# A fused delta-rule attention and two expert layers: the first pass written out, its steps in another order, its x split in three parts

**Profiler page.** How to read it: one execution, slowest core, us unless ns; L and a number is a source line. 1 busy time by engine, 2 the same in 40 slices (tenths; PEclk the granted TensorE clock), 3 DMA queues, 4 the chain that set the end, 5 groups by cost and what they waited for, 6 DMA issues and landing times.

```text
span 914.1 us, 26166 instructions
## 1 busy us (share of the span) xinstructions
PE 836.3 (91%) x10528; PEld 740.9 (81%) x10529; DVE 568.3 (62%) x1598; ACT 352.1 (39%) x613; POOL 86.3 (9%) x100
## 2 busy tenths in 40 slices
PE   3664799999999999999999999999979999999993
PEld 3564688889888888788888888789868989999893
DVE  5968896888678877787688843344743333333342
ACT  4463246443644354345534433424412222222231
POOL 1000000000020001000010001010121221212211
PEclk9785799999999999999999999999999999999997
DMA  8942572167116532484144314246151111111104
GB/s 121 307 106 46 96 150 70 48 124 135 41 47 119 120 62 41 80 147 79 29 85 97 77 35 88 57 84 204 35 167 51 36 51 35 43 43 40 46 19 148
DMA packets 148679, 77.94 MB, mean 85 GB/s; under 512 B 112864, under 2 KB 144608, under 8 KB 148192
## 3 DMA queue, kind: packets, MB, share of 16 engines
q1 hardware_dynamic: 143632, 66.59, 33.8%
q0 software_dynamic: 4096, 9.48, 3.4%
q10 hardware_dynamic: 848, 0.39, 0.2%
HBM read 59.30 MB, written 13.21 MB: 79 GB/s over the span
## 4 chain that ended last, share of the span: by engine, by line
PE 77%; DVE 9%; ACT 5%; issue 3%; DMA 2%; SPq 1%; ACTq 1%; POOL 0%; DVEq 0%; POOLq 0%
PE bank L560 20%; PE bank L541 19%; PE bank L627 11%; PE bank L652 10%; PE bank L637 2%; PE bank L411 2%; ACT gram_d L1079 2%; PE bank L462 2%; DVE inv_t L1450 1%; DVE inv_tmp L1444 1%; PE bank L442 1%; PE bank L473 1%; PE bank L522 1%; PE bank L490 1%; SPq L820 1%
## 5 line engine op out<-in xcount | busy, mean ns | idle before, releaser
L560 PE MATMUL bank<-wo_hi,g_hi 128*128 128x392 f32 x384 | 136.1, 354 | 1.9 <-DVE g_lo L1534 1.9
L560 PE MATMUL bank<-wo_lo,g_hi 128*128 128x392 f32 x384 | 131.4, 342 | 1.9 <-issue 1.9
L541 PE MATMUL bank<-x_hi,wi_hi 128*128 128x512 f32 x288 | 119.8, 416 | 12.6 <-DVE x_lo L1525 11.9
L560 PE MATMUL bank<-wo_hi,g_lo 128*128 128x392 f32 x384 | 131.1, 342 | 0.0
L1529 DVE SCALAR_TENSOR_TENSOR g_raw<-g_raw 128x512 f32<-128x512 f32 x96 | 66.1, 689 | 86.8 <-ACT g_raw L1152 83.5
L1152 ACT ACTIVATE g_raw<-bank 128x512 f32<-128x512 f32 x96 | 57.4, 597 | 158.4 <-PE bank L541 158.2
L541 PE MATMUL bank<-x_hi,wi_lo 128*128 128x512 f32 x288 | 114.4, 397 | 0.0
L541 PE MATMUL bank<-x_lo,wi_hi 128*128 128x512 f32 x288 | 114.4, 397 | 0.0
L1159 ACT ACTIVATE g_hi<-g_raw 128x512 fp32r<-128x512 f32 x96 | 60.8, 633 | 98.0 <-DVE g_raw L1529 98.0
L1534 DVE TENSOR_TENSOR g_lo<-g_raw,g_hi 128x512 fp32r<-128x512 f32 x96 | 66.1, 689 | 31.4 <-ACT g_hi L1159 30.1
L560 PEld LDWEIGHTS bank<-wo_hi,g_hi 128*128 128x128 f32 x384 | 72.2, 188 | 7.1 <-issue 3.1
(11 more groups left out here) (215 smaller groups left out, 1453.1 us busy)
## 6 DMA issues: line engine op xcount, KB each, us to landing
wo_lo<-wo_lo_d SPq DMA_DIRECT2D x80, 196.0 KB, 2.6
w_raw<-in_moe_w SPq DMA_DIRECT2D x4, 1536.0 KB, 7.8
x_rows<-stage SPq DMA_DIRECT2D x24, 192.5 KB
kq_in_rows<-in_k SPq DMA_DIRECT2D x6, 768.0 KB, 7.0
k_raw<-in_k SPq DMA_DIRECT2D x24, 192.0 KB, 4.2
vals<-in_v SPq DMA_DIRECT2D x48, 96.0 KB, 2.8
kq_in_rows<-in_q SPq DMA_DIRECT2D x6, 768.0 KB, 7.1
x_raw<-y_t SPq DMA_DIRECT2D x33, 96.0 KB, 2.4
```

The costliest lines, as they stand in the source:

```text
L541: mm = pe.matmul(bank[0][:], a[:, m, P * f:P * f + P], x[:, m, :], start=(m == 0 and x is x_hi and a is wi_hi), stop=(m == KT - 1 and a is ...
L560: mm = pe.matmul(acc[i][:, 0:DX], g[f % 2][:, P * i:P * i + P], w, start=(f == 0 and k == 0), stop=(f == FT - 1 and k == 2))
```

**Old kernel.**

| | us |
|---|---|
| median of 3 runs | 918.47 |
| lowest, highest | 916.96, 920.52 |
| the profiled execution | 915.83 |
| its span | 914.1 |
| TensorE busy | 836.3 (91%) |
| VectorE busy | 568.3 (62%) |
| ScalarE busy | 352.1 (39%) |

**Task.**

```python
# q, k, v: (4, 8, 768, 48), beta: (4, 8, 768)
k_n = k / (norm(k, axis=-1) + 1e-06)
state = zeros(B, H, 48, 48)
for t in range(768):
    y[:, :, t] = q[:, :, t] @ state
    v_old = k_n[:, :, t] @ state
    state += beta[:, :, t] * outer(k_n[:, :, t], v[:, :, t] - v_old)
x = y.transpose(0, 2, 1, 3).reshape(3072, 384)
h = x @ w_in                      # (384, 2048)
x = maximum(0.01 * h, h) @ w_out  # (2048, 384)
logits = x @ w_gate + modality_bias[modality_id]      # 8 experts
e_idx = argmax(logits); gate_w = softmax(logits)[e_idx]
for e in range(8):
    m = e_idx == e
    out[m] = gate_w[m] * (maximum(x[m] @ w1[e], 0) @ w2[e])   # 384 -> 1024 -> 384
```

**Modification.** The slots of `n = -2` and `n = -1` are gone from TensorE, ScalarE and VectorE: their steps are written out one after another, and the first step after them is slot 0 of pass 0. SyncE keeps its slots. The order of the steps differs: set 0's first query products stand among the gate weights, ahead of the merges; set 1's key products stand behind the updates and state sum of set 0; all of set 1's queries and their products stand ahead of the first up step. x of set 0 is split per block of 128 rows, each part with its own semaphores, and the first up step waits per part. At the start of pass 0, nine of the 31 inverse steps of set 1 are done instead of 14, and slots 0 to 3 hold the others. Some products have other PSUM banks.

```diff
-INV_FIRST = {-2: {13: (0, 12), 14: (12, 24), 15: (24, INV)}, -1: {10: (0, 5), 12: (5, 8), 13: (8, 10), 14: (10, 12), 15: (12, 14)},
-             0: {0: (14, 18), 1: (18, 22), 2: (22, 26), 3: (26, INV)}}
+INV_FIRST = {0: (9, 14), 1: (14, 20), 2: (20, 26), 3: (26, INV)}
...
+            def split_first_x():                                  # ScalarE
+                for m, pieces in enumerate((3, 4, 3)):
+                    act.wait_ge(x_part[m], 16 * pieces)
+                    act.activation(x_hi[:, m, :], x_raw[:, m, :], ACT.Copy).then_inc(s.xh, 1)
...
+            def split_first_x():                                  # VectorE
+                for m in range(KT):
+                    dve.wait_ge(s.xh, m + 1)
+                    dve.tensor_tensor(x_lo[:, m, :], x_raw[:, m, :], x_hi[:, m, :].bitcast(F32), ALU.subtract).then_inc(s.x0_rdy, 1)
+                dve.wait_ge(s.x0_rdy, KT)
+                dve.sem_inc(s.x_rdy, 1)
...
             # TensorE, in up(n, f)
                 for m in range(KT):
+                    if j == 0:
+                        pe.wait_ge(s.x0_rdy, m + 1)
...
             # TensorE, in gate_weights()
                         for m in range(4):
                             keys_t(1, m)
+                        gram_q(0, 0)
...
             # TensorE, instead of the slots of n = -2 and n = -1
+            for m in range(4):
+                keys_t(0, m)
+            gram_k(0, 0)
+            gram_k(0, 1)
+            betas()
+            for m in range(4):
+                queries_t(0, m)
+            gate_weights()
+            for m in range(2):
+                merge_x(0, m)
+            for m in range(2):
+                merge_p(0, m)
+            updates(0, 0)
+            gram_q(0, 1)
+            state_sum(0, 0)
+            gram_k(1, 0)
+            old_values(0, 1)
+            updates(0, 1)
+            for c in range(2):
+                for part in range(2):
+                    outputs(0, c, part)
+            gram_k(1, 1)
+            state_sum(0, 1)
+            for m in range(4):
+                queries_t(1, m)
+            gram_q(1, 0)
+            gram_q(1, 1)
+            up(0, 0)
...
             # ScalarE
+            copy_diag(0)
+            copy_p(0, 0)
+            copy_p(0, 1)
+            split_wi(0)
+            copy_u(0, 0, 0)
+            copy_u(0, 0, 1)
+            split_wi(1)
+            copy_gram(1, 0, 0)
+            split_wi(2)
+            copy_u(0, 1, 0)
+            copy_u(0, 1, 1)
+            copy_y(0, 0, 0)
+            copy_y(0, 0, 1)
+            split_wi(3)
+            copy_y(0, 1, 0)
+            copy_y(0, 1, 1)
+            begin_x()
+            copy_gram(1, 1, 0)
+            for m in range(4):
+                copy_t(q_t, "QT", 1, m)
+            split_wi(4)
+            split_wi(5)
+            roots(1)
+            split_first_x()
+            small_h(0, 0)
+            round_g(0, 0)
+            split_wo(0)
+            split_wo(1)
...
             # VectorE
+            for i in range(INV):
+                inverse(0, i)
+            inverse_turned(0)
+            inverse_out(0)
+            copy_x(0, 0)
+            copy_x(0, 1)
+            rest_gate_weights()
+            scale_v(0)
+            mask_q(0, 0, 0)
+            mask_q(0, 0, 1)
+            split_wi(0)
+            add_s(0, 0, 0)
+            add_s(0, 0, 1)
+            mask_q(0, 1, 0)
+            mask_q(0, 1, 1)
+            sub_w(0, 1, 0)
+            sub_w(0, 1, 1)
+            split_wi(1)
+            copy_gram(1, 0, 1)
+            split_wi(2)
+            split_wi(3)
+            copy_gram(1, 1, 1)
+            add_s(0, 1, 0)
+            add_s(0, 1, 1)
+            turn_gram(1)
+            split_wi(4)
+            split_wi(5)
+            norm(1)
+            scale_gram(1)
+            for i in range(4):
+                inverse(1, i)
+            split_first_x()
+            leaky(0, 0)
+            rest_g(0, 0)
+            for c in range(2):
+                mask_q(1, c, 0)
+                mask_q(1, c, 1)
+            split_wo(0)
+            split_wo(1)
+            for i in range(4, 9):
+                inverse(1, i)
```

More of the change, by code:

```diff
@@ L52 @@
           0: (18, 21), 1: (21, 25), 2: (25, 29), 3: (29, INV)}
-INV_FIRST = {-2: {13: (0, 12), 14: (12, 24), 15: (24, INV)}, -1: {10: (0, 5), 12: (5, 8), 13: (8, 10), 14: (10, 12), 15: (12, 14)},
-             0: {0: (14, 18), 1: (18, 22), 2: (22, 26), 3: (26, INV)}}
+INV_FIRST = {0: (9, 14), 1: (14, 20), 2: (20, 26), 3: (26, INV)}
 def steps_at(n, f):
     if f >= 10:
-        return n + 2, range(*(INV_FIRST[n] if n < 0 else INV_AT).get(f, (0, 0)))
-    return n + 1, range(*(INV_FIRST[0] if n == 0 else INV_AT).get(f, (0, 0))) if n >= 0 else range(0)
+        return n + 2, range(*INV_AT.get(f, (0, 0)))
+    return n + 1, range(*(INV_FIRST if n == 0 else INV_AT).get(f, (0, 0)))
 PARTS = {10: (0,), 11: (1,), 12: (2, 3)}
@@ L377, in slots, with first_slots, x_pieces_of_queue @@
         def slots():
-            for n in range(-2, TT):
-                for f in range(8 if n == -2 else 0, FT):
+            for n in range(TT):
+                for f in range(FT):
                     yield n, f
+        def first_slots():
+            for f in range(8, FT):
+                yield -2, f
+        def x_pieces_of_queue(q):
+            for i, (dst, src) in enumerate(pieces_of_x(0, HEADS)):
+                if i % 2 == q:
+                    yield dst, src, (0, 0, 0, 1, 1, 1, 1, 2, 2, 2)[i]
         @block.tensor
@@ L436, in gram_q @@
                 if (t, c) == (0, 0):
[L437 removed]
+                    pe.wait_ge(s.beta_cp, 1)
                 to = [fill(("QK", t, c, odd)) for odd in range(2)]
@@ L482, in updates @@
                     pe.wait_ge(s.vals_rdy, 1)
+                    pe.wait_ge(s.wx_rdy, 1)
                 else:
@@ L532, in up @@
                 j = FT * n + f
-                if f == 0:
+                if f == 0 and n:
                     pe.wait_ge(s.x_rdy, n + 1)
-                    if n == 0:
-                        pe.wait_ge(s.wi_split, 2 * KT)
-                if j:
+                if j == 0:
+                    pe.wait_ge(s.wi_split, 2 * KT)
+                    pe.wait_ge(*is_drained(("QK", 0, 1, 0)))
+                else:
                     pe.wait_ge(s.hs_ev, j)
                 for m in range(KT):
+                    if j == 0:
+                        pe.wait_ge(s.x0_rdy, m + 1)
                     for a, x in ((wi_hi, x_hi), (wi_hi, x_lo), (wi_lo, x_hi)):
@@ L662, in slot @@
             def slot(n, f):
-                cur, nxt, ff = is_set(n + 1), is_set(n + 2), n >= 0
-                if ff and f < FT - 1:
+                cur, nxt = is_set(n + 1), is_set(n + 2)
+                if f < FT - 1:
                     up(n, f + 1)
[L666 to L669, removed]
                 if cur:
@@ L705, in slot @@
                         queries_t(n + 2, 1)
-                    if f == 15 and n > -2:
+                    if f == 15:
                         gram_q(n + 2, 0)
-                if n == -1 and f == 4:
-                    gate_weights()
                 if n == TT - 1 and f >= FT - 2:
@@ L714, in slot @@
                     block_t(Blk(0, f - FT + 2))
-                if ff:
-                    down(n, f)
-                if f == FT - 1 and 0 <= n < TT - 1:
+                down(n, f)
+                if f == FT - 1 and n < TT - 1:
                     up(n + 1, 0)
                 if cur:
-                    if f == 5 and n >= 0:
+                    if f == 5:
                         old_values(n + 1, 0)
@@ L723, in slot @@
                         state_sum(n + 1, 0)
-                    if f in (10, 11) and n >= 0:
+                    if f in (10, 11):
                         outputs(n + 1, f - 10, 1)
                 if nxt:
-                    if f == (8 if n == -2 else 1) and n != -1:
+                    if f == 1:
                         keys_t(n + 2, 0)
                         keys_t(n + 2, 1)
-                    if f == (9 if n == -2 else 2) and n != -1:
+                    if f == 2:
                         keys_t(n + 2, 2)
                         keys_t(n + 2, 3)
-                    if f == (10 if n == -2 else 6) and n != -1:
+                    if f == 6:
                         gram_k(n + 2, 0)
-                    if f == (11 if n == -2 else 8) and n != -1:
+                    if f == 8:
                         gram_k(n + 2, 1)
-                        if n == -2:
-                            betas()
                     if f == 13:
@@ L816, in load_x, with begin_x @@
                 sp.wait_ge(*is_drained(("Y", n, 1, 1)))
-                if n:
-                    sp.wait_ge(s.x_rdy, n)
-                for dst, src in pieces_of_x(HEADS // 2 if n == 0 else 0, HEADS):
+                sp.wait_ge(s.x_rdy, n)
+                for dst, src in pieces_of_x(0, HEADS):
                     sp.dma_start(dst, src).then_inc(s.x_in, 16)
+            def begin_x():
```

(147 more changed lines are left out.)

41 lines of the change are left out of this document (9 added, 32 removed).

**After the run.** The kernel needs nearly the same time, 0.43% more.

| | before | changed |
|---|---|---|
| median of 20 runs, us | 918.4 | 922.27 |
| lowest, highest | 915.02, 922.37 | 918.81, 926.57 |
| the profiled execution | 915.83 | 924.71 |
| its span | 914.1 | 923.0 |

The ratio is 1.0043, with a 95% interval of 1.0028 to 1.0058: the change costs 3.9 us. The two profiled executions stand 8.9 us apart, more than the medians: that of before is 2.6 us under its median, that of the changed kernel 2.4 us over. Times within the traces are therefore compared from mark to mark, and totals by the medians.

The account below looks back on a forecast made before the run. VectorE, full with TensorE in the first four down steps, was taken as the bound: 3.9 us owed less 0.7 sooner is 3.2 late, one us of slack, given as 918.5 + 3 = 921.5 us, range 915 to 926.5.

Parts of the forecast that it names:

- a debt of VectorE's: First four down steps, VectorE full at 25.66 of 26 us: inverse steps 9 to 13 still owed there, 3.9 us.
- the arrival: VectorE's start of the second leaky step, forecast near 109 us, 0.7 us sooner than before.
- the delay forecast for the end of the full stretch: At the fifth down step: 3.9 us owed less 0.7 us gained, so 3.2 us late.
- VectorE owes five inverse steps inside the down steps, 3.9 us.: Inverse steps 9 to 13, done before 109.77 us until now, fall inside the down steps: about 0.8 us each, 3.9 us.
- is paid in time: First four down steps: with TensorE and VectorE both full, what VectorE owes there was claimed to lengthen the time.
- The x transfers start near 76 us.: Ahead of the first up step: start near 76 us instead of 81.08, with set 1's key products out of the way.
- ScalarE is busy to 87 us ahead of x, then norm, scaling and four steps take 5 to 6 us.: Ahead of the first up step: ScalarE's work to 87 us, then VectorE's 5 to 6 us, so it starts near 94.
- The first down step comes near 105 us, the second leaky step near 109.: Start of pass 0: first down step 3 to 4 us sooner, VectorE's second leaky step 0.7 us sooner.
- One us of slack, the rest stays.: First down steps: TensorE has one us of slack against the 3.2 us delay; the rest stays to the end.
- The split in three: x ahead of the first up step: with three parts, the first could be taken up four us after the transfers start.
- The other side: x split when it lands, near 84 us: first up step ends near 88, kernel 912 us; over 0.5% faster had 0.14.

**Why the prediction was right.**

The prediction was 921.5 us, 3 us slower than before, from a debt of VectorE's: steps that it has still to do inside a stretch where it is already full. The kernel took 922.27, 3.9 us slower (ratio 1.0043, interval 1.0028 to 1.0058). The way of counting held, the debt less what VectorE gains in arriving sooner; but the arrival was forecast 0.7 us sooner and came 1.9 us later. That 3 stands so near 3.9 is in part luck: by the prediction's own terms the sum is 2.2, and the delay forecast for the end of the full stretch was 3.2 us where the trace has 5.5.

**The main cause.** In the changed kernel VectorE reaches the start of pass 0 with five more of set 1's inverse steps undone (3.85 us) and gets to its second leaky step, the one between the second up step and its down step, 1.9 us later than before (111.63 against 109.77). In the first four down steps it was already full (25.66 of 26 us before, 25.86 after), so both add up: its sixth leaky step starts at 135.72 instead of 130.18 us. It comes later with less done because it sat idle. From 76 us to the second leaky step its idle time is 9.6 us (2.33, 1.94, 0.82, 3.79, 0.76) against 3.7 before (0.23, 0.56, 1.33, 1.53); the 6.0 us between them are about the 3.85 us of undone steps and the 1.9 us of later arrival. The largest piece, 3.79 us, lies between the split of x and the first leaky step: norm, scaling and four inverse steps stand ahead of the split, and nothing stands behind it while TensorE does the first up step; before, a state sum and three inverse steps stood there. With only the split of x moved ahead of the norm, that idle time was gone, the first and the sixth leaky step were both 3.2 us earlier, and the kernel took 919.66 us, 1.0011 of before. With inverse steps 9 to 13 left out, 3.85 us of VectorE's work, it took 918.67 us, 1.0013 of before. In both, the interval holds 1. Their ratios lie 0.0032 and 0.0030 under that of the changed kernel; from the intervals, an estimate of the uncertainty of these differences is 0.0027, so both are clear of noise, if narrowly. No run undoes the new order of steps or the new PSUM banks by themselves; they have to share what is left, ratios of 1.0011 and 1.0013 with 1 inside the intervals.

The same sum gives the sixth leaky step to within 0.2 us in every run: steps owed, plus the delay at the second leaky step, plus VectorE's idle time between the two (us, all against the kernel before):

| what was changed | owed | second leaky step | idle | sum | sixth leaky step |
|---|---|---|---|---|---|
| the whole change | 3.85 | +1.86 | 0 | 5.7 | +5.5 |
| the same, with x split ahead of the norm | 3.85 | -1.32 | 0 | 2.5 | +2.4 |
| the same, with inverse steps 4 to 8 ahead of the first leaky step | 3.85 | -0.22 | 1.56 | 5.2 | +5.1 |
| the same, with inverse steps 9 to 13 left out | 0 | +2.36 | 1.21 | 3.6 | +3.5 |
| the same, with the query products behind the first merges | 3.85 | +2.76 | 0 | 6.6 | +6.4 |
| the same, with x in one part | 3.85 | +3.13 | 0 | 7.0 | +6.8 |
| five inverse steps moved, in the kernel before | 3.85 | -3.66 | 0 | 0.2 | 0.0 |

**"VectorE owes five inverse steps inside the down steps, 3.9 us."** The size was right: 3.85 us. The sentence that what VectorE owes there "is paid in time" holds only with the arrival counted in, as the prediction's sum does: with these five steps moved in the same way in the kernel before, the second leaky step came 3.7 us sooner and the sixth at the same time (130.20 against 130.18), and the kernel took 920.26 us (1.0017, interval 0.9997 to 1.0037).

**"The x transfers start near 76 us."** They started at 78.5 instead of 81.1, half of what was forecast as won. The step that failed was that set 0's updates would follow the first merges sooner, without set 1's key products between them. They started at 59.49 us, later than before (58.7), since the merges ended later and TensorE stood still in the middle of them. With set 0's first query products behind the first merges, where the change has them ahead, the merges began 3.8 us earlier, TensorE stood still for 3.2 us, the updates started at 59.28, and the kernel took 924.7 us. So the late merges are not the loss either.

**"ScalarE is busy to 87 us ahead of x, then norm, scaling and four steps take 5 to 6 us."** It finished its roots at 88.8 and its split of x at 90.3; norm, scaling and four steps took 5.4 us (89.98 to 95.35). The term was right, and with the transfers 2.5 us later the first up step started at 96.2 instead of the forecast 94, against 92.1 before.

**"The first down step comes near 105 us, the second leaky step near 109."** 108.05 and 111.63: 0.9 us sooner and 1.9 us later than before. The 0.7 us forecast as won were 1.9 us lost, which with the debt makes the 5.5 us at the sixth leaky step instead of 3.2.

**"One us of slack, the rest stays."** By the prediction's own terms 3.2 less one is 2.2, so 920.7 us and not 921.5. The trace shows no such slack taken off: the delay grew from 5.5 us at the sixth leaky step to 7.7 at the end of pass 0.

**What the sum left out.** TensorE's clock. Waiting for VectorE, TensorE was busy for 23.02 of 26 us in the first four down steps instead of 24.95, and behind a wait of 2.05 us its granted clock fell: 0.57 from 138 to 146 us, where a merge took 3.43 instead of 2.21 us and a matmul of 392 columns 0.53 instead of 0.34. That is a part of the further 2.2 us by which the profiled execution falls behind up to the end of pass 0. What such a fall costs shows with the five inverse steps moved in the kernel before: the sixth leaky step was on time, the clock was 0.50 from 136 to 138 us, and the end of the pass came 0.9 us late. The Trainium skill, TensorE: Matmul & The Clock Gate, "What's actually happening", says that the clock gate goes by how busy the array has been recently. The trace agrees with it in these two kernels, 1.00 over 26 us at 24.95 busy before, and 0.57 here behind the emptier stretch. But the waits alone don't settle it: with inverse steps 4 to 8 moved into the idle gap, TensorE waited 0.94 and 2.08 us ahead of this merge and the clock fell to 0.50; with steps 9 to 13 left out it waited 0.93 and 2.06 us and the clock stayed at 1.00. What made the difference is not shown. The lower clock was also seen earlier: with steps 4 to 8 moved, 2.1 us were won at the second leaky step, the first down step then ran at the lower clock for 4 us, and only 0.4 us were left at the sixth (921.06 us). That 5.5 us at the sixth leaky step and 7.7 us at the end of pass 0 stand beside 3.9 us by the medians is not all explained: one profiled execution of each is compared, and they lie on opposite sides of their medians by 5 us in sum.

**The split in three.** It helps: with x in one part the first up step came 1.90 instead of 0.83 us behind the start of VectorE's split, and the kernel took 922.91 us (1.006, interval 1.0038 to 1.0082), which doesn't resolve so small a gain. x had been split on ScalarE by 90.3 us, and VectorE only came to it at 95.35, so the finer waits could not win more than about 1 us.

**The other side**, 912 us if ScalarE and VectorE came to x when it landed, didn't occur: they came to it behind their other steps. Even with VectorE splitting x first the kernel was at 919.66 us: there ScalarE came to x at 89.1 us, behind weight splits and roots, and VectorE at 90.4, behind its weight splits, so this side was never tested.

**What to carry to other kernels.**

Where an engine is full in the next stretch, count its idle time ahead of that stretch, not only the steps moved: work that can be done while another engine runs the first step belongs behind the input that this step waits for, not ahead of it. Work moved into a full stretch cost nothing at the end of that stretch where the engine arrived there earlier by as much. And an engine that makes TensorE wait can cost more than the waits: behind a wait of 2.05 to 2.08 us its clock fell in six of the seven kernels here that had one, and stayed up in the seventh.

**What was not expected of the hardware.**

TensorE stands still near 51 to 57 us in every version, in the middle of a group of products and with no semaphore behind it: 2.13 us before, 1.34 with the change, 3.27 with the inverse steps moved, 3.19 with the query products behind the first merges, 1.63 with x split first, 2.17 with five inverse steps left out, 1.90 with x in one part, and 2.66 with the steps moved in the kernel before. In the changed kernel and its five variants the updates then start within 0.8 us of each other (58.71 to 59.49), whatever came before.

Busy DMA engines don't explain it. In the kernel before they are full with small packets all through the standstill (51.38 to 53.51 us); from 52 to 54 us its DMA view has:

```profile
DMA packets 1738, 0.33 MB, mean 166 GB/s; under 512 B 1738, under 2 KB 1738, under 8 KB 1738
```

In the changed kernel the standstill runs from 56.42 to 57.76 us, and from 56 to 58 us they are all but empty:

```profile
DMA packets 6, 0.00 MB, mean 0 GB/s; under 512 B 6, under 2 KB 6, under 8 KB 6
```

What stays the same is the place in TensorE's program. In the changed kernel and the four variants that keep its order there, the standstill comes behind the 69th product of the second merges each time, though that is reached between 54.1 and 56.4 us; with the query products moved it comes behind the sixth of these, and in both runs of the order before behind the seventh product of the second merges. That TensorE waits there for its own instructions would fit this, and the last transfer of the instruction queues ahead of the end lands 1.4 to 3 us before it each time; no run moved them, so it is not shown.
